# Weight sums of the seven-product layer made and split during layer 1, in a two-layer fp32 kernel on TensorE

**Profiler page.** How to read it: one execution, slowest core, us unless ns; L and a number is a source line. 1 busy time by engine, 2 the same in 40 slices (tenths; PEclk the granted TensorE clock), 3 DMA queues, 4 the chain that set the end, 5 groups by cost and what they waited for, 6 DMA issues and landing times.

```text
span 1488.4 us, 24920 instructions
## 1 busy us (share of the span) xinstructions
PE 1446.3 (97%) x9716; PEld 1260.2 (85%) x9716; DVE 744.1 (50%) x1278; ACT 678.6 (46%) x1308; POOL 74.4 (5%) x102
## 2 busy tenths in 40 slices
PE   5999999999999999999798899999999999999999
PEld 3889989898989999899676788888888888888897
DVE  5543342524334342444455665666566665665454
ACT  4656454555546354546443444334343343333333
POOL 0000000000000000001434500000000000000000
PEclk9999999999999999999899999999999999999999
DMA  7834334343433431222443333444144514443262
GB/s 253 291 120 133 121 121 132 97 136 107 138 113 126 128 116 47 74 87 88 140 164 129 136 133 98 129 128 155 30 152 124 153 53 134 122 124 102 98 194 100
DMA packets 135157, 186.96 MB, mean 126 GB/s; under 512 B 37504, under 2 KB 59776, under 8 KB 135040
## 3 DMA queue, kind: packets, MB, share of 16 engines
q1 hardware_dynamic: 135040, 185.38, 38.9%
HBM read 148.24 MB, written 37.09 MB: 125 GB/s over the span
## 4 chain that ended last, share of the span: by engine, by line
PE 88%; DMA 3%; issue 3%; POOL 2%; DVE 2%; ACT 2%; SPq 0%; POOLq 0%; ACTq 0%; DVEq 0%
PE y_ps L676 9%; PE y_ps L675 9%; PE y_ps L674 9%; PE y_ps L720 8%; PE y_ps L721 8%; PE y_ps L722 8%; PE h_ps L706 6%; PE h_ps L708 6%; PE h_ps L707 6%; PE h_ps L657 5%; PE h_ps L659 4%; PE h_ps L658 4%; PE at_ps L586 2%; DMA w_raw<-in_moe_w_in 2%; POOL w_sum L484 1%
## 5 line engine op out<-in xcount | busy, mean ns | idle before, releaser
L676 PE MATMUL y_ps<-g_hi,w_out_lo 128*128 128x288 f32 x1024 | 301.3, 294 | 0.0
L674 PE MATMUL y_ps<-g_hi,w_out_hi 128*128 128x288 f32 x1024 | 301.2, 294 | 0.0
L675 PE MATMUL y_ps<-g_lo,w_out_hi 128*128 128x288 f32 x1024 | 300.9, 294 | 0.0
L1138 DVE TENSOR_TENSOR g_lo<-g_all,g_hi 128x288 fp32r<-128x288 f32 x256 | 117.0, 457 | 352.0 <-ACT g_hi L852 350.8
L720 PE MATMUL y_ps<-w_out_hi,g_hi 128*128 128x512 f32 x576 | 225.6, 392 | 4.1 <-ACT y_sb L840 3.8
L846 ACT ACTIVATE g_all<-h_ps 128x288 f32<-128x288 f32 x256 | 105.8, 413 | 269.4 <-PE h_ps L659 269.1
L721 PE MATMUL y_ps<-w_out_hi,g_lo 128*128 128x512 f32 x576 | 225.2, 391 | 0.0
L722 PE MATMUL y_ps<-w_out_lo,g_hi 128*128 128x512 f32 x576 | 225.0, 391 | 0.0
L706 PE MATMUL h_ps<-x_hi,w_ring 128*128 128x512 f32 (+1 forms) x560 | 209.1, 373 | 16.3 <-POOL w_ring L490 9.5
L707 PE MATMUL h_ps<-x_lo,w_ring 128*128 128x512 f32 (+1 forms) x560 | 208.1, 372 | 0.0
L708 PE MATMUL h_ps<-x_hi,w_ring 128*128 128x512 f32 (+1 forms) x560 | 207.8, 371 | 0.0
(11 more groups left out here) (104 smaller groups left out, 1856.8 us busy)
## 6 DMA issues: line engine op xcount, KB each, us to landing
w_ring<-w_products SPq DMA_DIRECT2D x224, 256.0 KB, 2.7
w_in_raw<-in_moe_w_in SPq DMA_DIRECT2D x32, 1024.0 KB, 5.2
w_products<-w_ring SPq DMA_DIRECT2D x56, 256.0 KB, 2.0
v_nat<-in_v SPq DMA_DIRECT2D x16, 640.0 KB, 5.6
kT<-in_k SPq DMA_DIRECT2D x16, 576.0 KB, 4.5
qT<-in_q SPq DMA_DIRECT2D x16, 576.0 KB, 3.9
x_layer<-y_sb SPq DMA_DIRECT2D x64, 144.0 KB, 2.5
out_y<-y_sb SPq DMA_DIRECT2D x36, 256.0 KB, 2.5
```

Source lines behind the costliest of these rows:

```text
L674: nc.tensor.matmul(y_ps[j][:, 0:HT], w_out_hi[:, c, js], gh, start=c == 0, stop=False)
L675: nc.tensor.matmul(y_ps[j][:, 0:HT], w_out_hi[:, c, js], gl, start=False, stop=False)
L676: last = nc.tensor.matmul(y_ps[j][:, 0:HT], w_out_lo[:, c, js], gh, start=False, stop=c == FC - 1)
```

**Starting point.**

- time, median of 3 runs: 1488.62 us (1488.39 to 1488.85)
- profiled execution, its own time: 1490.17 us
- its span: 1488.4 us
- PE busy: 1446.3 us (97%)
- PEld busy: 1260.2 us (85%)
- DVE busy: 744.1 us (50%)
- ACT busy: 678.6 us (46%)
- POOL busy: 74.4 us (5%), 102 instructions
- w_ring<-w_products: x224, 256.0 KB each, 2.7 us to landing
- w_products<-w_ring: x56, 256.0 KB each, 2.0 us to landing

**Task.**

```python
def reference(q, k, v, p, w1_in, w1_out, w2_in, w2_out):
    # q, k, v: (8, 8, 576, 64); p: (8, 8, 32, 64)
    packed = softmax(scale * p @ k.T) @ v
    x = softmax(scale * q @ packed.T) @ packed      # (4608, 512)
    h = x @ w1_in                                   # (4608, 2048)
    x = (h * tanh(softplus(h))) @ w1_out            # layer 1
    h = x @ w2_in                                   # (4608, 2048)
    return (h - tanh(h)) @ w2_out                   # layer 2
```

**Change tried.** The memory that layer 2 alone uses during layer 1 (the wider g_hi, g_lo and y_sb) now holds narrow layer-1 versions of these tiles and, in the space left, w_raw2 and three new slots (w_new) for the sums and splits. The 56 products' weights are made during tiles 2 to 13 of layer 1, ten for each batch of the attention: four in the even tile, six in the odd one. The engines are the same as before. SyncE stores each to DRAM from w_new; w_raw2 is loaded from positions among those stores. In layer 2 every group, the first included, loads its weights from DRAM into w_ring; the first waits of g_hi's slots 2 and 3 change with the layout. Hunks with the renaming to the narrow tiles alone are left out.

```diff
--- before.py
+++ after.py
@@ -54,6 +54,8 @@
     FREED = {4: 1, 2: 3, 3: 5, 5: 6, 7: 7, 6: 8}
     NM = len(ORDER)
     NSLOT = 9
+    NNEW = 3
+    WB = 10
     NWQ = NPAIR * NM
     NW = NQ * NWQ
@@ -105,7 +107,7 @@
         x_lo = sb(whole, "x_lo", [P, NM, KH, TN], F32R)
         h11 = sb(whole, "h11", [P, TN])
         h21 = sb(whole, "h21", [P, TN])
-        w_raw2 = sb(whole, "w_raw2", [P, KC, 2 * P])
+        sb(whole, "attention_end", [P, 2 * TN])
         with ExitStack() as ctx:
@@ -113,8 +115,6 @@
             w1_raw = sb(ctx, "w1_raw", [P, 2, PIECE])
         with ExitStack() as ctx:
             w_ring = sb(ctx, "w_ring", [P, NSLOT, 2, KH, P], F32R)
-        with ExitStack() as ctx:
-            w_sum = sb(ctx, "w_sum", [P, NSLOT, 2, KH, P])
         a2_hi, a2_lo = [], []
         for a in range(2):
             a2_hi.append(sb(whole, f"a2_hi{a}", [P, NR, S], F32R))
@@ -125,6 +125,17 @@
         packed = sb(whole, "packed", [P, NR, 2, D])
         g_all1 = sb(whole, "g_all1", [P, 2, HT])
         sb(whole, "t_h_end", [P, 2 * TN - NR * 2 * D - 2 * HT])
+
+        with ExitStack() as ctx:
+            w_raw2 = sb(ctx, "w_raw2", [P, KC, 2 * P])
+            w_new = sb(ctx, "w_new", [P, NNEW, 2, KH, P], F32R)
+            sb(ctx, "w_end", [P, 3 * KC * (TN - HT) - KC * 2 * P - NNEW * 4 * P])
+            g_hi1 = sb(ctx, "g_hi1", [P, 4, HT], F32R)
+            g_lo1 = sb(ctx, "g_lo1", [P, 4, HT], F32R)
+            y_sb1 = sb(ctx, "y_sb1", [P, KC, HT])
+        with ExitStack() as ctx:
+            sb(ctx, "w_raw2_place", [P, KC, 2 * P])
+            w_sum = sb(ctx, "w_sum", [P, NNEW, 2, KH, P])
         g_hi = sb(whole, "g_hi", [P, 4, TN], F32R)
         g_lo = sb(whole, "g_lo", [P, 4, TN], F32R)
         y_sb = sb(whole, "y_sb", [P, KC, TN])
@@ -182,7 +193,8 @@
         w2_ring = [sem(f"w2_ring{i}") for i in range(2)]
         w2_hi_ready, w2_lo_ready = sem("w2_hi_ready"), sem("w2_lo_ready")
         x_in, x_sum_ready, x_hi_ready, x_lo_ready = sem("x_in"), sem("x_sum_ready"), sem("x_hi_ready"), sem("x_lo_ready")
-        w_in, w_stored = ([sem(f"{n}{i}") for i in range(NSLOT)] for n in ("w_in", "w_stored"))
+        w_in = [sem(f"w_in{i}") for i in range(NSLOT)]
+        w_stored = [sem(f"w_stored{i}") for i in range(NNEW)]
         w_raw_in, w_sum_ready, w_hi_ready, w_lo_ready = sem("w_raw_in"), sem("w_sum_ready"), sem("w_hi_ready"), sem("w_lo_ready")
         m_done, m_copied, m_added = sem("m_done"), sem("m_copied"), sem("m_added")
@@ -253,24 +265,18 @@
             return h2_ps[(m + 2) % 4][:, 0:width(q)]
         def wait_stored(engine, m):
-            engine.wait_ge(w_stored[m % NSLOT], 16 * (m // NSLOT + 1))
-
-        def wait_slot(engine, m):
-
-            if m >= NSLOT:
-                engine.wait_ge(m_done, m - NSLOT + 1)
-                if m - NSLOT < NWQ:
-                    wait_stored(engine, m - NSLOT)
-            elif (m + 1) * KH * P <= NR * S:
-                engine.wait_ge(h_done, (NT1 - 2) * FC)
-            else:
-                engine.wait_ge(h_done, NT1 * FC)
+            engine.wait_ge(w_stored[m % NNEW], 16 * (m // NNEW + 1))
+
+        def wait_new(engine, m):
+
+            if m >= NNEW:
+                wait_stored(engine, m - NNEW)
         def w_block(i, j):
             return w_raw2[:, (j - 1) * KH:j * KH, (i - 1) * P:i * P]
         def whole_w(m):
-            return w_sum[:, m % NSLOT, 1]
+            return w_sum[:, m % NNEW, 1]
         def raw_x(q, product):
             return x_raw[:, ORDER.index(product), :, 0:width(q)]
@@ -336,23 +342,31 @@
                     sp.wait_ge(h_done, (NT1 - 1) * FC + FC // 2)
                 sp.dma_start(w2_raw_view(i), w_out_rows(w2_out, i)).then_inc(w2_ring[i % 2], 16)
-            def store_w(m):
-                sp.wait_ge(w_lo_ready, m + 1)
-                sp.dma_start(w_products[m], w_ring[:, m % NSLOT].rearrange("p a k f -> p (a k f)").bitcast(F32)
-                             ).then_inc(w_stored[m % NSLOT], 16)
+            def make_w(b, first, end):
+
+                for m in range((b - 1) * WB + first, (b - 1) * WB + end):
+                    if m % NM == NM - 2 and m // NM + 1 < NPAIR:
+                        load_w2_in(m // NM + 1)
+                    if 0 <= m < NWQ:
+                        sp.wait_ge(w_lo_ready, m + 1)
+                        sp.dma_start(w_products[m], w_new[:, m % NNEW].rearrange("p a k f -> p (a k f)").bitcast(F32)
+                                     ).then_inc(w_stored[m % NNEW], 16)
             def load_w(m):
-                wait_slot(sp, m)
+
+                if m >= NSLOT:
+                    sp.wait_ge(m_done, m - NSLOT + 1)
+                elif (m + 1) * KH * P <= NR * S:
+                    sp.wait_ge(h_done, (NT1 - 2) * FC)
+                else:
+                    sp.wait_ge(h_done, NT1 * FC)
                 wait_stored(sp, m % NWQ)
                 sp.dma_start(w_ring[:, m % NSLOT].rearrange("p a k f -> p (a k f)").bitcast(F32), w_products[m % NWQ]
                              ).then_inc(w_in[m % NSLOT], 16)
             def load_w2_in(i):
-                if i == 0:
-                    sp.wait_ge(pw_lo_ready, B * NF * NR)
-                    sp.wait_ge(a2_lo_ready, NG + 2)
-                else:
+                if i >= 1:
                     sp.wait_ge(w_sum_ready, len(SUMS) * i)
                     sp.wait_ge(w_lo_ready, NM * (i - 1) + ORDER.index(3) + 1)
                 sp.dma_start(w_raw2[:, :, :], w2_in.rearrange("(c p) f -> p c f", p=P)[:, :, i * 2 * P:(i + 1) * 2 * P]
@@ -361,7 +375,7 @@
             def store_y1(T):
                 for j in range(KC):
                     sp.wait_ge(y_drained, T * KC + j + 1)
-                    sp.dma_start(x_layer1[j * P:(j + 1) * P, T * HT:(T + 1) * HT], y_sb[:, j, 0:HT]).then_inc(y1_stored, 16)
+                    sp.dma_start(x_layer1[j * P:(j + 1) * P, T * HT:(T + 1) * HT], y_sb1[:, j, :]).then_inc(y1_stored, 16)
             def store_y2(T):
                 for j in range(KC):
@@ -410,6 +424,7 @@
             load_q(1, 0)
             load_q(1, 1)
             load_w_in(1, 0)
+            load_w2_in(0)
             for b in range(B - 1):
                 load_w_in(b + 1, 1)
                 if b >= 1:
@@ -419,6 +434,8 @@
                         load_kp(b + 2, r)
                     if b >= 1:
                         regroup_a1(NR * (b + 1) + r)
+                if b >= 1:
+                    make_w(b, 0, 4)
                 if b + 2 < B:
                     for r in range(NR):
                         load_v(b + 2, r)
@@ -427,30 +444,28 @@
                 if b + 2 < B:
                     load_q(b + 2, 1)
                 load_w_in(b + 1, 2)
+                if b >= 1:
+                    make_w(b, 4, 6)
                 load_w_in(b + 1, 3)
+                if b >= 1:
+                    make_w(b, 6, 8)
                 if b + 2 < B:
                     load_w_in(b + 2, 0)
+                if b >= 1:
+                    make_w(b, 8, WB)
             store_y1(NT1 - 3)
             load_x(0)
-            load_w2_in(0)
             store_y1(NT1 - 2)
-            load_w2_out(0)
-            load_w2_out(1)
             for m in range(4):
-                store_w(m)
-            for i in range(2, NPC - 2):
+                load_w(m)
+            for i in range(NPC - 2):
                 load_w2_out(i)
-            load_w2_in(1)
             for m in range(4, NSLOT):
-                store_w(m)
+                load_w(m)
             for group in range(NQ):
                 for pair in range(group * NPAIR, (group + 1) * NPAIR):
                     for m in range(NM * pair + NSLOT, NM * (pair + 1) + NSLOT):
-                        if m == NM * pair + NSLOT + 4 and pair + 2 < NPAIR:
-                            load_w2_in(pair + 2)
-                        if m < NWQ:
-                            store_w(m)
-                        elif m < NW:
+                        if m < NW:
                             load_w(m)
                     if pair == 0:
                         store_y1(NT1 - 1)
@@ -477,7 +492,7 @@
                 if product not in SUMS:
                     return
                 pool.wait_ge(w_raw_in, 16 * (m // NM + 1))
-                wait_slot(pool, m)
+                wait_new(pool, m)
                 one, op, other = {1: (w_block(1, 1), ALU.add, w_block(2, 2)), 2: (w_block(2, 1), ALU.add, w_block(2, 2)),
                                   5: (w_block(1, 1), ALU.add, w_block(1, 2)), 6: (w_block(2, 1), ALU.subtract, w_block(1, 1)),
                                   7: (w_block(1, 2), ALU.subtract, w_block(2, 2))}[product]
@@ -487,7 +502,7 @@
                 product = ORDER[m % NM]
                 pool.wait_ge(w_hi_ready, m + 1)
                 w = whole_w(m) if product in SUMS else w_block(1, 1) if product == 3 else w_block(2, 2)
-                nc.gpsimd.tensor_tensor(w_ring[:, m % NSLOT, 1], w, w_ring[:, m % NSLOT, 0].bitcast(F32),
```

(48 more changed lines are left out.)

**Predicted.** The prediction took GpSimd and its feed to bound layer 2's first pairs: 20.1 us of TensorE waits plus 4.4 us of clock gained, about 5 us given back, so 1488.6 - 24.5 + 5 = 1469 us, range 1462 to 1483.

**Effect.** The edit saved 1.2% of the run time.

| | before | after |
|---|---|---|
| time, median | 1488.73 us (1488.39 to 1490.20) | 1470.99 us (1468.89 to 1472.24) |
| ratio, 95% interval | | 0.9878 (0.9860 to 0.9895) |
| span of the profiled execution | 1488.4 us | 1468.1 us |

The account below looks back on a forecast made before the run.

Parts of the forecast that it names:

- The place of the bottleneck: First pairs of layer 2: bound by GpSimd and its feed, not TensorE, which loses 20.1 us between 690 and 860 us.
- the first group would run as the later groups do: Layer 2: the first group now loads products as later groups do, in which TensorE is full.
- The clock term: Layer 2's pauses: 13.28 us of work ran at granted clock 0.67; full clock would shorten it by about 4.4 us.
- The cost: Start of layer 2: about 5 us given back for late ring slots, ScalarE waiting for output weights, and remaining low clock.
- short waits behind the regrouping in SyncE's queue: Layer 1: a few short waits where a weight store stands behind the regrouping of attention; nothing added for them.
- The bad case: Layer 1: in-order ScalarE and SyncE waits stall TensorE 2 us in each of twelve tiles; about 1492 us; slower 0.08.

**Why the prediction was right in time and direction, and where its terms missed.**

**Main cause.** The change gains because the weights of layer 2's first group no longer wait, pair by pair, for a reload of one raw buffer while TensorE needs them. From 713 to 850 us of the kernel before, GpSimd stood still seven times for that reload (total, times, longest in us):

```profile
POOL w_sum L484 <- DMA w_raw<-in_moe_w_in: 31.8, 7, 4.8
```

The kernel before with that reload left out for seven of the eight pairs, and with all sums, roundings and stores still in the first group, took 1470.37 us against 1489.09 us. From the third on its pairs of chunks fell from between 17.1 and 19.3 us to 15.08 and then 14.96 us, the lengths they have after the change, and its first group gained 19.1 us of the 29.5 us that the change gains there. Of the rest, 2.6 us belong to the roundings on ScalarE in the first two pairs, measured by adding them back to the changed kernel. The last 7.8 us, by subtraction, also lie in the first two pairs. There the kernel before makes the last three weights of the first pair and the first two of the second only after layer 1's last up product. With the one raw load TensorE still waited 5.2 and 3.1 us there and ran part of the time at half clock, and the chain of work ahead of these waits runs over those late weights and over output weights that ScalarE and VectorE had still to round and split. How the 7.8 us divide between the two was not isolated by a run.

**The place of the bottleneck held.** The prediction said that the first pairs of layer 2 are bound by GpSimd and its feed. It read 20.1 us of waits of TensorE there; 0.8 us is left. It also said that the first group would run as the later groups do. It does: 14.96 us a pair in both.

**The clock term was too small.** The prediction took 4.4 us from the two windows at 0.67 between 730 and 750 us. The trace of before has two more stretches below full clock in the same group, which a look at all windows of 700 to 840 us shows:

```profile
780.00:790.00 10.00, 7.58 (x27) 5.86 (x26) 3.86 (x6) 4.05 (x10) 4.89 (x7) 0.83 0.34 120
...
820.00:830.00 10.00, 9.13 (x33) 7.43 (x34) 6.45 (x10) 4.50 (x10) 6.68 (x10) 0.83 0.41 154
```

They add (7.58 + 9.13) x 0.17 = 2.8 us, so that waits and clock make 27.3 us of the 29.5 us measured, where the prediction counted 24.5; the remaining 2.2 us are not assigned. A clock of 0.67 or 0.83 in a window is a mixture of two levels. The kernel with one raw load shows both in its chain of work (start us, us, what), one matmul of 512 columns every 0.43 us at half clock and every 0.23 us at full clock:

```profile
735.37 0.43 PE h_ps L703
735.79 0.43 PE h_ps L704
...
755.50 0.24 PE h_ps L705
755.74 0.23 PE h_ps L703
```

The Trainium skill, page "TensorE: Matmul & The Clock Gate", Part 1, states that the gate which follows TensorE's activity passes either 1.2 or 2.4 GHz and nothing between. The trace agrees, with 0.43 and 0.23 us.

**The cost was put at the wrong place.** The prediction gave back 5 us at the start of layer 2, for ring slots that load late and for ScalarE waiting for output weights. Those cost about 1 us: the second pair took 15.97 us instead of 14.96, 0.8 us of it the one wait that is left. It added nothing for layer 1, where it named short waits behind the regrouping in SyncE's queue. Layer 1 lost 8.7 us up to the first product. About 6 us of that is a single event. The raw weights of the seventh pair were issued behind the regrouping in tile 10, at 497.6 us; ScalarE, next in line for a rounding of their sum, sat idle for 9.0 us, mish came late, TensorE waited 2.7 us and then ran at half clock for 6.8 us. With that one load issued ahead of the regrouping the tile took 43.1 us instead of 49.0 and the kernel 1465.44 us instead of 1470.99.

**A term that the prediction did not have.** Some 2.4 us come from the layout itself. The kernel before with nothing but the narrow tiles loses 0.16 us in every tile of layer 1, in the matmuls that read the moved tiles. From tile 1 on layer 1 lost 9.3 us; the late load and the layout make 8.3 of them. Most of the rest is 0.8 us in tile 2, where ScalarE waited 4.1 us for a sum and TensorE 0.4 us.

**The sum.** For layer 2 the prediction had a net gain of 24.5 - 5 = 19.5 us, and 29.5 were measured, 10.0 more. For layer 1 it had nothing, and 8.7 us were lost. The two misses nearly cancel: that 1469 us lay within 2 us of the measured 1470.99 us is luck. The bad case that the prediction named, TensorE losing 2 us in each of twelve tiles, did not come true. Apart from tile 10, tiles 1 to 13 took 43.1 to 43.9 us against 42.9 to 43.4 us before.

**What to carry to other kernels.**

Move preparation of data into a stage with idle engines when a single staging buffer is refilled between the steps of a stage that TensorE should bound; count every stretch below full clock in the gain, not the worst one alone. Then walk through each issue of the in-order DMA queue for the new work, over all phases in which the two periods (here ten weights for each batch and seven for each pair) can meet: one load behind an unrelated wait cost 5.6 us beside the 17.7 us that the change gained, a quarter of what it could have given. Of ScalarE's five waits for a sum in layer 1, that of 9.0 us cost TensorE a wait of 2.7 us and its full clock, that of 4.1 us came with one of 0.4 us, and the three of 3.2 to 3.5 us with none.

**What the runs showed of the hardware that was not expected.**

Moving the tiles that TensorE streams, from rows of 512 to rows of 288 values at another place, made each matmul of 288 columns about 1 ns slower in its distance to the next (131.7 to 132.7 ns). All four kernels with the moved tiles show it, and neither of the two without. Whether the place or the pitch does it was not separated.

VectorE's subtractions for layer 1's lo parts, 458 ns and at most 461 ns before, took up to 1026 ns once GpSimd worked in layer 1 too (median 459 ns, mean 475 ns). First before, then after (min/median/max ns):

```profile
L1138 DVE TENSOR_TENSOR g_lo<-g_all,g_hi x256: 417/458/461, 28.7 to 713.0; 128x288 fp32r<-128x288 f32 x128
```

```profile
L1142 DVE TENSOR_TENSOR g_lo<-g_all,g_hi x256: 417/459/1026, 27.7 to 721.6; 128x288 fp32r<-128x288 f32 x128
```

With the narrow tiles alone, and no work of GpSimd between, the longest was 461 ns. The Trainium skill, page "SBUF — State Buffer", section "Who interferes with whom", says that VectorE and GpSimd share a pair of SBUF ports under an exclusive lock, and that a VectorE instruction with two inputs in SBUF contends with a GpSimd instruction that reads SBUF. The trace agrees: all 11 subtractions that took over 470 ns began while an operation of GpSimd ran, and ended 0.31 us after it; the longest is prolonged by 565 ns, less than one 0.73 us operation of GpSimd. In the other direction, a GpSimd operation that began 6 ns after a subtraction took 1.04 us in place of 0.73, and the subtraction kept its 448 ns.
